# The second layer of a feed-forward block, second half of its hidden rows, as seven products in seven banks

### Which function is being tuned?

```python
def _moe2_ref(x, U, V, w_ch1, w_ch2):
    xt = x.transpose(0, 2, 1)
    h = xt @ U @ V
    u = x + h.transpose(0, 2, 1)                  # 8 x 576 tokens x 512
    ch = np.maximum(u @ w_ch1, 0.0) @ w_ch2       # 512 -> 2048 -> 512
    return (u + ch).astype(np.float32)
```

### Which lines change?

In pass 1 the second layer, too, becomes a Strassen-Winograd scheme over quadrants of 256 x 256: the hidden unit's four quarters become seven operands (`hid7`), the weights seven (`c2w`, prepared in pass 0 by GpSimd and ScalarE at 4 of its units, stored to DRAM and loaded at the start of pass 1), and the seven products accumulate over the four units of a block in banks 6, 7, 5, 0, 1, 2 and 3. The four rounds of the first layer share bank 4. At a block's end the seven banks are combined into the output: three copies by ScalarE (`p1`, `p7`, `p5`), eight additions by VectorE and four by GpSimd (`fold`), which also adds u and the partial sum. The loads of the items (first-layer operands) of pass 1 are ordered anew.

```diff
 def pe_slot(k):
+    if k >= HALF:
+        q = [("q", (k - 1, e)) for e in Q_ORDER] if k > HALF else [(x, k - 1) for x in "abcd"]
+        r = [("r" + n, k) for n in "1234"] if k < UNITS else []
+        if not r:
+            return q
+        if k == HALF:
+            return [x for pair in zip(r, q) for x in pair]
+        return [r[0], q[0], r[1], q[1], q[2], r[2], q[3], q[4], r[3], q[5], q[6]]
...
+A11_, A12_, A22_, S3_, S2_, S1_, S4_ = range(ITEMS)
+Q_ORDER = [A11_, A22_, S3_, S1_, S2_, A12_, S4_]
+Q_BANK = {A11_: 6, A22_: 7, S3_: 5, S1_: 0, S2_: 1, A12_: 2, S4_: 3}
+DRAINS = ["h21", "h22", "u2", "o11", "w12", "o12", "o21", "o22"]
...
 def act_slot(k):
+    if b > NB and s == 0:
+        extra[1].append(("drain_1", (b - NB - 1, "p1")))
+        extra[2] += [("drain_1", (b - NB - 1, "p7")), ("drain_1", (b - NB - 1, "p5"))]
...
+    if k > HALF:
+        steps += [("hs3", k - 1), ("hs", k - 1), ("h21", k - 1), ("hs4", k - 1)]
     steps += extra[0]
+    if HALF <= k < UNITS:
+        return (steps + [("e1", k)] + extra[1] + [("e2", k), ("h11", k)] + extra[2] + [("e3", k), ("hcc", k)] + extra[3] + [("e4", k)]
+                + extra[4])
...
 def dve_slot(k):
+        elif k <= UNITS:
+            steps = [("c21", k - 1), ("s4", k - 1), ("lcc", k - 1), ("ls3", k - 1), ("ls", k - 1), ("l21", k - 1), ("ls4", k - 1)]
+        if k == UNITS:
+            return steps + drains(*DRAINS)
+        steps += drains("u2", "o11") if s == 1 else drains("o21", "o22") if s == 2 else []
+        steps += [("uu", k), ("l11", k)]
+        steps += drains("h21", "h22") if s == 0 else drains("w12", "o12") if s == 1 else []
+        return steps + [("cc", k), ("r22", k), ("s3", k), ("s1", k), ("s2", k)]
...
+            def q_product(n, e):      # TensorE; its waits are left out here
+                w = {A11_: R11_, A12_: R21_, A22_: T4_, S3_: T3_, S2_: T2_, S1_: T1_, S4_: R22_}[e]
+                hi, lo = c2w[:, W_PLACE[u], 0, w], c2w[:, W_PLACE[u], 1, w]
+                for t in range(2):
+                    o = ps[:, Q_BANK[e], t * QUAD:(t + 1) * QUAD]
+                    h, l = hid7[:, 0, e, t * P:(t + 1) * P], hid7[:, 1, e, t * P:(t + 1) * P]
+                    nc.tensor.matmul(o, h, hi, start=u == 0 and t == 0, stop=False, skip_group_check=True)
+                    nc.tensor.matmul(o, h, lo, start=False, stop=False, skip_group_check=True)
+                    last = nc.tensor.matmul(o, l, hi, start=False, stop=u == 3, skip_group_check=True)
+                last.then_inc(q_done, 1)
```

More of the change, by code:

```diff
@@ L307, in dve_slot, with drains @@
         (after if k == 1 else before).append(("w_ch2", k + 1))
[L308 to L317, removed]
+    if k >= HALF:
+        n = b - NB - 1
+        def drains(*what):
+            return [("drain_1", (n, x)) for x in what] if n >= 0 else []
+        if k == HALF:
+            steps = [("c21", k - 1), ("l21", k - 1), ("lcc", k - 1)]
+        elif k <= UNITS:
+            steps = [("c21", k - 1), ("s4", k - 1), ("lcc", k - 1), ("ls3", k - 1), ("ls", k - 1), ("l21", k - 1), ("ls4", k - 1)]
+        else:
+            return []
+        if k == UNITS:
+            return steps + drains(*DRAINS)
[3 more added lines that the diff above has]
+        return steps + [("cc", k), ("r22", k), ("s3", k), ("s1", k), ("s2", k)]
     steps = []
@@ L433, in program @@
         o_sb = put("o_sb", [P, 4, DM], F32, end["prods"])
+        hid7 = put("hid7", [P, 2, ITEMS, NW], F32R, place["raw"])
+        xs = put("xs", [P, 4, DM], F32, end["hid7"])
+        part_3 = put("part_3", [P, 3, DM], F32, end["xs"])
+        assert end["part_3"] <= place["prods"] and place["hid7"] >= end["u_items"]
         u_blocks = [put("u_blocks0", [P, 4, KC, HB], F32, end["o_sb"]), put("u_blocks1", [P, 4, KC, HB], F32, place["blocks"])]
@@ L447, in program @@
         assert end["late_items"] <= end["lv"]
+        part_4 = put("part_4", [P, DM], F32, end["late_items"])
+        g_sb = put("g_sb", [P, DM], F32, end["part_4"])
+        u2_sb = put("u2_sb", [P, DM], F32, end["g_sb"])
+        assert end["u2_sb"] <= place["ident"]
+        s3_sb = put("s3_sb", [P, NW], F32, place["u_blocks0"])
         assert top[0] <= ARENA, top[0]
@@ L487, in source, with s2_s1, part, quadrant @@
                     T1: by_32(t1_sb[:]), T2: by_32(t2_sb[:]), T4: by_32(t2_sb[:])}[e]
+        def s2_s1():
+            return prods[:, 2:6].rearrange("p (a b) n -> p a b n", b=2)[:, :, 1]
+        def part(j):
+            return part_3[:, j] if j < 3 else part_4[:]
+        def quadrant(tensor, t, d):
+            return tensor[:, 2 * t:2 * t + 2, d * QUAD:(d + 1) * QUAD]
+        def bank(e):
+            return ps[:, Q_BANK[e]].rearrange("p (t n) -> p t n", t=2)
+        def halves(tensor):
+            return tensor[:].rearrange("p (t n) -> p t n", t=2)
         def c2_pair(tensor, n, part):
@@ L513, in program @@
         xu_landed = [sem(f"xu_landed{n}") for n in range(4)]
-        u_landed = [sem(f"u_landed{n}") for n in range(4)]
+        xs_landed = [sem(f"xs_landed{n}") for n in range(4)]
         u_moved = [sem(f"u_moved{n}") for n in range(4)]
@@ L644, in store_item, with load_item, load_single, load_w @@
                 sp.dma_start(items_d[b, e], item(b, e).bitcast(F32)).then_inc(item_stored[e], 16)
[L646 to L650, removed]
+            def load_item(b, e):
+                sp.wait_ge(item_stored[e], 16 * NB)
+                sp.dma_start(item(b, e).bitcast(F32), items_d[b - NB, e]).then_inc(item_landed[b % 2][e // 2], 16)
+            def load_single(b, e):
+                if b > NB:
+                    sp.wait_ge(round_done, 16 * b - 4 + {T1: 2, T3: 3, B22: 3, T4: 4}[e])
+                load_item(b, e)
+            def load_w(u):
+                if u:
+                    sp.wait_ge(w_stored, W_BASE + 16 * u)
+                else:
+                    sp.wait_ge(z_ready, 2 * PAIRS)
+                src = w_c2.rearrange("p (q a b) n -> p q a b n", q=2, a=2)[:, 1, :, u].rearrange("p f (d n) -> p f d n", d=2)
+                for e, f, d in ((R11_, 0, 0), (R21_, 1, 0), (R22_, 1, 1), (T3_, 0, 1)):
+                    sp.dma_start(c2s_raw[:, 1, e], src[:, f, d]).then_inc(w_landed, 16)
+            def store_w(u):
+                sp.wait_ge(c2_ready, 4 + u + 1)
+                sp.dma_start(c2w_d[u], c2s[:].bitcast(F32)).then_inc(w_stored, 16)
+            def load_c2w(u):
+                sp.dma_start(c2w[:, W_PLACE[u]].bitcast(F32), c2w_d[u]).then_inc(c2w_landed[u], 16)
             sp.wait_ge(x_lo, T * PAIRS)
@@ L740, in _ @@
                         load_z(Z_BLOCKS[b + 1], n)
+                if k == 20:
+                    load_w(0)
+                elif k in (22, 25, 28, 31):
+                    store_w((k - 22) // 3)
+                    if k < 31:
+                        load_w((k - 19) // 3)
                 if b == NB - 1:
                     if s == 0:
-                        load_items(NB)
+                        sp.wait_ge(w_stored, W_BASE + 16 * 4)
+                        sp.wait_ge(u_ready, NT)
+                        sp.wait_ge(round_done, 16 * (NB - 1))
+                        for e in (B11, T2, B21, T1, T3, B22):
+                            load_item(NB, e)
@@ L744, in _ @@
                     else:
                         load_c1(3 + s)
-                    if s > 1:
-                        load_c2(2 + s)
+                    if s == 3:
+                        sp.wait_ge(ch2_done, 4 * (HALF - 2))
+                        load_c2w(0)
             load_c1(7)
-            load_c2(6)
-            load_c2(7)
-            load_items(NB + 1)
-            for b in range(NB, 2 * NB):
-                for j in range(4):
[L754 to L763, removed]
+            sp.wait_ge(round_done, 16 * NB)
@@ new lines, in _ @@
+            load_item(NB, T4)
+            load_c2w(1)
+            sp.wait_ge(ch2_done, 4 * HALF)
+            load_c2w(2)
+            load_c2w(3)
+            for e in (B11, T2, B21):
+                load_item(NB + 1, e)
+            for b in range(NB, 2 * NB):
+                n = b - NB
+                if b + 1 < 2 * NB:
+                    for e in (T1, T3, B22, T4):
+                        load_single(b + 1, e)
+                if b + 2 < 2 * NB:
+                    for e in (B11, T2, B21):
+                        load_item(b + 2, e)
+                for j in range(4):
+                    sp.wait_ge(drained_1, 8 * n + (6 if j < 2 else 8))
+                    if j < 2:
+                        sp.wait_ge(folded, 4 * (n + 1))
+                    sp.dma_start(out[(4 * n + j) // T, (4 * n + j) % T], o_sb[:, j]).then_inc(out_stored[j], 16)
@@ L837, in store_part, with load_part @@
                 pool.dma_start(part_d[4 * b + j], o_sb[:, j]).then_inc(part_stored[j], 16)
-            def load_part(b, j):
-                n = b - NB
+            def load_part(n, j):
                 if n == 0:
+                    pool.wait_ge(ch2_done, 4 * HALF)
```

(139 more changed lines are left out.)

230 lines of the change are left out of this document (177 added, 53 removed).

### Where does the old version spend its time?

One profiled execution on the slowest core, in us unless ns is written; L12 is line 12 of the kernel. 1 busy time (PEld: TensorE's weight loads), 2 busy tenths in 40 slices (PEclk: granted clock), 3 DMA queues, 4 the chain that ended last, 5 costly groups with the idle time before them and its releaser, 6 DMA issues.

```text
span 1285.0 us, 25107 instructions
## 1 busy us (share of the span) xinstructions
PE 1267.7 (99%) x9583; PEld 1137.0 (88%) x9583; DVE 731.7 (57%) x1269; ACT 585.0 (46%) x1227; POOL 253.3 (20%) x333
## 2 busy tenths in 40 slices
PE   6999999999999999999999999999999999999998
PEld 5899889889988998899898899999999999999997
DVE  7868547844864567866656655444643344334434
ACT  4545534643563436645544544444533333333332
POOL 5403111210311256300000000007711011101110
PEclk9999999999999999999999999999999999999999
DMA  9233403421240348567666756545642455235521
GB/s 319 74 99 90 142 1 91 115 92 42 80 131 10 101 145 313 193 219 237 227 215 224 242 179 208 197 180 194 233 169 87 171 213 195 84 149 213 211 90 45
DMA packets 128269, 199.80 MB, mean 155 GB/s; under 512 B 49120, under 2 KB 72032, under 8 KB 127904
## 3 DMA queue, kind: packets, MB, share of 16 engines
q1 hardware_dynamic: 117360, 162.88, 37.7%
q0 software_dynamic: 10800, 35.40, 7.6%
HBM read 120.11 MB, written 78.12 MB: 154 GB/s over the span
## 4 chain that ended last, share of the span: by engine, by line
PE 95%; DVE 1%; DMA 1%; ACT 1%; SPq 1%; issue 1%; DVEq 0%; ACTq 0%
PE ps L1366 21%; PE ps L1367 20%; PE ps L1368 20%; PE ps L1568 9%; PE ps L1567 9%; PE ps L1566 9%; PE ps L1383 2%; PE ps L1410 1%; DMA qk_in<-in_qkv 1%; PE ps L1476 1%; PE ps L1477 1%; PE ps L1521 1%; PE ps L1522 1%; PE ps L1545 0%; SPq L560 0%
## 5 line engine op out<-in xcount | busy, mean ns | idle before, releaser
L1568 PE MATMUL ps<-u_items,c1w 128*128 128x256 f32 x848 | 240.0, 283 | 0.0
L1567 PE MATMUL ps<-u_items,c1w 128*128 128x256 f32 x848 | 239.8, 283 | 0.0
L1566 PE MATMUL ps<-u_items,c1w 128*128 128x256 f32 x848 | 239.1, 282 | 0.2 <-DVE u_items L1284 0.2
L1366 PE MATMUL ps<-c,hid 128*128 128x512 f32 x576 | 227.7, 395 | 0.0
L1367 PE MATMUL ps<-c,hid 128*128 128x512 f32 x576 | 227.3, 395 | 0.0
L1368 PE MATMUL ps<-c,hid 128*128 128x512 f32 x576 | 224.2, 389 | 0.0
L1292 DVE TENSOR_TENSOR prods<-prods 128x512 f32<-128x512 f32 x72 | 51.2, 711 | 258.8 <-ACT prods L1081 258.8
L1566 PEld LDWEIGHTS ps<-u_items,c1w 128*128 128x128 f32 x848 | 161.7, 191 | 11.4 <-DVE u_items L1284 0.8
L1567 PEld LDWEIGHTS ps<-u_items,c1w 128*128 128x128 f32 x848 | 161.7, 191 | 9.5
L1568 PEld LDWEIGHTS ps<-u_items,c1w 128*128 128x128 f32 x848 | 161.7, 191 | 0.0
L1368 PEld LDWEIGHTS ps<-c,hid 128*128 128x128 f32 x576 | 108.3, 188 | 24.8
(11 more groups left out here) (152 smaller groups left out, 2796.1 us busy)
## 6 DMA issues: line engine op xcount, KB each, us to landing
items_d<-u_items SPq DMA_DIRECT2D x63, 512.0 KB, 3.4
u_items<-items_d SPq DMA_DIRECT2D x43, 512.0 KB, 8.9
qk_in<-in_qkv SPq DMA_DIRECT2D x36, 512.0 KB, 3.8
late_items<-items_d SPq DMA_DIRECT2D x20, 512.0 KB, 12.2
zx_raw<-x SPq DMA_DIRECT2D x36, 256.0 KB, 3.2
xu<-x SPq DMA_DIRECT2D x36, 256.0 KB, 3.6
u_d<-xu SPq DMA_DIRECT2D x36, 256.0 KB, 3.6
part_d<-o_sb POOLq DMA_DIRECT2D x36, 256.0 KB, 3.3
```

Source lines behind the costliest of these rows:

```text
L1366: nc.tensor.matmul(outs, lh, rh, start=first, stop=False)
L1566: nc.tensor.matmul(o, hi, u[:, 0, c], start=first and c == 0, stop=False, skip_group_check=True)
L1567: nc.tensor.matmul(o, hi, u[:, 1, c], start=False, stop=False, skip_group_check=True)
L1568: last = nc.tensor.matmul(o, lo, u[:, 0, c], start=False, stop=stop and c == 1, skip_group_check=True)
```

### What were the times without the change?

| | before |
|---|---|
| median of 3 runs | 1286.8 us (1286.41 to 1287.4) |
| the profiled execution: its time, its span | 1286.72 us, 1285.0 us |
| PE busy | 1267.7 us (99%) |
| VectorE (DVE), ScalarE (ACT), GpSimd (POOL) busy | 731.7, 585.0, 253.3 us |
| share of PE in the chain that ended last | 95% |
| pass 1 (880 to 1280 us): PE, DVE, ACT, POOL busy | 400.0, 178.4, 148.6, 78.3 us |
| granted TensorE clock in pass 1 | 1.00 |

### What happened to the run time?

The edit cost 3.3% of the run time.

| | before | changed |
|---|---|---|
| median | 1286.98 us (1286.41 to 1287.4, 4 runs) | 1329.88 us (1326.64 to 1331.42, 4 runs) |
| ratio, 95% interval | 1 | 1.033 (1.0311 to 1.035) |
| span of the profiled execution | 1285.0 us | 1328.5 us |
| one block in the steady part of pass 1 | 42.24 us | 44.4 to 44.8 us |
| VectorE busy in such a block | 17.49 us | 35.74 us |

The account below looks back on a forecast made before the run. TensorE was taken to set the second pass's time: 1286.8 - 17.3 (matmuls) + 7 (first-round waits) + 7 (block ends) + 4.5 (end) + 0.5 (weights) = 1288.5 us, range 1279 to 1297.

Parts of the forecast that it names:

- The saving of TensorE: Second pass: 42 matmuls of 256 columns replace 24 of 512, 0.48 us less in each of 36 units, 17.3 us less.
- The wait behind the first round: All rounds share bank 4; one product covers 0.84 us of the eviction, leaving 0.2 us idle per unit, 7 us.
- A block's end: ScalarE copies bank S1 before evicting the third round; fourth round starts late, 0.9 us for 8 blocks, 7 us.
- The making and loading of the weights: Making and loading the new weights lies beside the first pass's matmuls; 0.5 us allowed.
- The end: After the last products, six VectorE additions of 0.68 us, partly behind GpSimd's, add 4 to 5 us.
- The direction: Whole kernel: slower by over 0.2% given chance 0.43, within 0.2% 0.24, faster by over 0.2% 0.33.

Follow-up runs that it names:

- e1: Not a run: ScalarE's operation that empties (evicts) the first round's bank in each unit of pass 1, source line L1273 in the changed kernel.

### Why was the prediction wrong, and where it was right?

**The main cause.** The seven-product scheme gave GpSimd eight additions of 128 x 512 per block of pass 1, and VectorE's operations that read two tiles of SBUF, the engines' memory on the chip, do not run while GpSimd adds: with these additions cut to 8 columns (u and the partial sums then missing from nearly all of the output) the kernel took 1300.77 us instead of 1329.88, and with idle additions of 448 columns put back on memory that nobody else uses it took 1317.05 us. A VectorE operation of 0.42 us lasts up to 2.3 us beside such an addition, 7.4 us per block in all (35.74 us busy against 28.30). VectorE's chain then delivers ScalarE's operands late, ScalarE's eviction of bank 4 stands behind them in its queue, and TensorE waits for the bank. By the idle additions 16.3 of the 29.1 us are this hold-up alone; for the other 12.8 us the spare additions were shorter than the real ones, and nothing separates that from the waits for GpSimd's results.

The Trainium skill, page "SBUF — State Buffer", section "SBUF: two separate sides", says that VectorE and GpSimd share one pair of ports under an exclusive lock, that a VectorE operation takes it with two SBUF inputs (against a GpSimd operation that reads SBUF) or in a fast mode, that whichever starts first has it for the whole instruction, and that the other "fully blocks". The traces agree on the blocking: the 78 stretched operations of VectorE in pass 1 end 0.28 to 0.30 us (256 columns) or 0.55 us (512 columns) behind the end of a GpSimd addition, and GpSimd's additions were held in the same way. On who comes first they agree only roughly: operations of VectorE whose record starts up to 0.66 us before that of GpSimd's addition, more than the 0.42 us that they last alone, were held too. The profile's times on GpSimd are rough; why was left open.

**The saving of TensorE: right.** 42 matmuls of 256 columns instead of 24 of 512 were forecast at 5.04 us against 5.52 per unit, 17.3 us in all. The new matmuls start 0.12 us apart. With GpSimd's additions cut, the drains moved and one product moved from the first round to the last, a block took 40.81 us; 0.49 us of that is one wait for VectorE, and the rest is the forecast 40.32.

**The wait behind the first round, forecast 0.1 to 0.3 us per unit, said 0.2: right.** It measured 0.22 us. With the drains moved and the additions cut it was all that was left of a block's waits (0.98 us), and giving the first round a second product removed it.

**A block's end, forecast 0.9 us: this is the step that failed.** It said: "With some lateness in the next unit that is 0.9 us for 8 blocks, 7 us." The copy of bank S1 ahead of the third round's eviction cost 0.7 us, near the 0.86 us worked out (2.3 less 1.44). But a block of the changed kernel loses 4.2 us over the matmuls (44.5 against 40.3) and only 0.9 of that are the first rounds: 3.4 us are the block's end and the lateness that it leaves in the next two units, nearly four times the forecast. The term that was put at nothing is GpSimd's: VectorE's additions were priced at 0.68 us, from rows of a kernel in which GpSimd adds nothing in pass 1, and GpSimd's eight had no price in a block at all. Beside them VectorE's additions lasted up to 1.8 us, and VectorE was busy 7.4 us longer per block. With the additions cut a block loses 1.5 us in all, and 0.9 + 4 x 0.2 = 1.7 had been forecast: the sum was right for a kernel without GpSimd's part. Over eight blocks the error is about 20 us, of the 41 us by which the forecast was too low.

**The making and loading of the weights, forecast 0.5 us: wrong.** In the traces units 22 to 36, in which they are made, took 5.2 us longer than before. With the loads issued one unit after the store, not right behind it, the trace shows 2.6 us and the kernel took 1324.87 us. The forecast counted engines' work and not that SyncE's queue waits in order: it stood up to 8.8 us for a store to land, and the gathers that feed the next block stood behind it.

**The beginning of pass 1: not forecast at all.** Units 36 to 41 lost 9.9 us; 6.0 of these went with the additions. What makes the other 3.9 was argued from the timeline only: evictions of pass 1's rounds behind the drains of pass 0 in ScalarE's queue.

**The end, forecast 4 to 5 us of VectorE's additions: near in size, by luck.** The end cost 8.8 us. By the timelines the last matmul starts at 1281.21 us before and at 1315.35 now, and the last addition ends 1.3 and 6.3 us behind it: 5.1 us more. With GpSimd's additions cut it is only 2.2 us more, so over half of this, too, is GpSimd's. (The forecast read the last matmul at 1280.69 us in the earlier trace rows; that row is the last matmul in the chain of waits, and three more follow it, which the chain leaves out.) From the last addition to the end of the span it was 2.6 us and is 6.8, 4.2 us more, and this was not forecast. Between the last `e1` and the last matmul 0.6 us are saved. The chain of waits behind the last matmul:

```profile
1315.44 1.26 POOL o_sb L976
1316.71 1.23 POOLq L393
...
1317.96 1.74 DVE o_sb L1575
...
1321.09 0.60 DVE o_sb L1575
```

GpSimd is in the chain, and a VectorE addition beside its last one takes 1.74 us, 0.68 alone.

Of the 4.2 us behind the last addition 0.8 are stores: the last one lands 2.9 us behind it (1324.6), where it was 2.1 us before (1284.6). The other 3.4 us are a GpSimd instruction, the DRAIN at the program's end, which the page's chain doesn't follow. The changed kernel, then the kernel before (line, engine, count, duration in ns, start in us):

```profile
L393 POOLq DRAIN  x1: 11945/11945/11945, 1316.3 to 1316.3; - x1
...
L393 SPq DRAIN  x1: 7/7/7, 1324.9 to 1324.9; - x1
```

```profile
L356 POOLq DRAIN  x1: 10730/10730/10730, 1248.8 to 1248.8; - x1
```

SyncE is done at 1324.9 us and GpSimd's DRAIN at 1328.2, 0.2 us before the span ends. It ends 9.1 us behind the end of GpSimd's last addition (1319.1). That distance is the same 9.1 us in all seven kernels with the new scheme, also where the last addition has 8 columns. Before, GpSimd's DRAIN was over at 1259.5, while TensorE still worked. So the last fold on GpSimd set when the kernel ended. That the 3.4 us go if another engine does it is an estimate; no run tried it.

**The direction** was right, slower, but by luck: the forecast was 1.7 us more than before, the small difference of 17.3 us saved and 19 us of costs, and 42.9 us were measured. The sum without GpSimd's additions in pass 1 was nearer: 1288.5 us forecast; 1300.8 measured with that part gone. Of the difference of 12.3 us, 5.5 are the weights (6.0 against 0.5), 3.9 the beginning of pass 1 and 2 the end (6.5 against 4.5, where the DRAIN not thought of and additions priced too high partly cancel).

### What carries over to other kernels?

A GpSimd addition beside a busy VectorE isn't free work on a third engine: add up to its duration to VectorE's (here 7.4 us for eight additions of 1.3 us), and see whose chain then comes late. When matmuls are cut by a scheme that needs more additions, price a block in which all engines work at once, not each engine's share; here 1.92 us of TensorE's time per block was bought with 18 us of VectorE's. Moving the drains to other places in the queues gained nothing by itself (1331.74 us): GpSimd's whole additions then lay beside another part of VectorE's chain. And look at what each engine still has to finish behind its last useful instruction, not only at the stores.

### What did the runs show that was not expected?

An operation of VectorE with one input was stretched too, not only those with two. VectorE and GpSimd in the changed kernel, timelines:

```profile
1008.25 1.27 DVE L1589 TENSOR_SCALAR prods<-prods 128x256 f32<-128x256 f32 x1
1009.44 1.49 DVE L1595 SCALAR_TENSOR_TENSOR s_sb<-prods 128x256 f32<-128x256 f32 x1
```

```profile
1007.70 2.95 POOL L976 TENSOR_TENSOR o_sb<-o_sb,xs 128x512 f32<-128x512 f32 x2 [0.88 <-DVE o_sb L1575]
```

The maximum with a constant (L1589) lasts 0.29 us when GpSimd is idle and 1.27 us here. The Trainium skill, page "SBUF — State Buffer", section "SBUF: two separate sides", names a fast mode as the other condition of the lock. No row here names the mode, but the durations fit it: what is left of L1589 behind the end of GpSimd's addition is 0.15 us, about half of the 0.28 to 0.30 us of a two-input operation of the same 256 columns.

The additions that read a bank of the accumulator and one SBUF tile were not held: by kind they average 0.68 to 0.69 us, against 0.68 in the earlier trace rows. Few of them run beside a GpSimd addition; the clearest lies whole within one, GpSimd's from 1315.44 to 1316.70 in the chain above, which keeps its 1.26 us (timeline of VectorE):

```profile
1315.56 0.68 DVE L1575 TENSOR_TENSOR o_sb<-ps,g_sb 128x512 f32<-128x512 f32 x1
```

After TensorE had waited 3.6 us at 844.9 the granted clock fell. Windows of the changed kernel, the granted clock being the third number from the end:

```profile
849.40:852.80 3.40, 3.40 (x12) 2.81 (x11) 2.63 (x6) 3.37 (x9) 0.19 (x1) 0.50 0.38 154
945.00:948.40 3.40, 3.40 (x18) 3.40 (x17) 1.16 (x4) 1.06 (x3) 0.00 (x0) 0.50 0.15 28
```

For 3.4 us the clock was at its lower level, half speed: matmuls of 512 columns followed each other after 0.43 us instead of 0.23. The same came after a wait of 2.5 us at 942. None of the waits of 0.4 to 1.2 us in the steady blocks did this. As an estimate, each of the two stretches cost half of its 3.4 us, 1.7 us; the first is part of the weights' 5.2 us and the second of the 9.9 us at the beginning of pass 1.
